# Output tile transposed by VectorE in 32x32 blocks instead of by TensorE

### Which function is being tuned?

```python
h = mab(I, x)                    # softmax(scale * I x^T) x, 32 inducing points
x = mab(x, h)                    # softmax(scale * x h^T) h, [12480, 128]
t = x @ w_in                     # [12480, 2048]
x = (np.maximum(t, 0.0) + alpha * np.minimum(t, 0.0)) @ w_out
u = x @ w_in2                    # [12480, 2048]
out = (u * np.cos(u)) @ w_out2   # [12480, 128]
```

### What was edited?

The transpose moves to VectorE: one instruction reads the tile from PSUM and transposes each 32x32 block within its place, so that partition 32g+k of `out_stage` holds, for each of the 15 blocks b of the tile, the 32 channels of group g of token 32b+k. Four stores, one for every 32 channels, place the blocks in the output, each row of a block being 128 bytes. For tokens to lie in order, `copy_a` now writes the columns of `a_t` in token order, with a stride of four elements. The factor 2 pi moves into the gate product. The two copies and the four TensorE transposes are gone, with their buffer and semaphores; the last product of the next tile still waits for `stage_set`.

```diff
--- before.py
+++ after.py
@@ -67,7 +67,8 @@
 
 
     x_tok = x.rearrange("(t p j) c -> p t (j c)", p=TB, j=J)
-    out_tok = out.rearrange("(i q p j) c -> i q p (j c)", q=2, p=TB, j=J)
+    DB = TILE // 32
+    out_tok = out.rearrange("(i q b k) (g c) -> i q g k b c", q=2, b=DB, k=32, c=32)
 
     ctx = ExitStack()
     with ctx:
@@ -140,8 +141,7 @@
         gate_lo = sb("gate_lo", [128, 2, 2, TILE], F32R)
         y1_hi = sb("y1_hi", [128, 2, TILE], F32R)
         y1_lo = sb("y1_lo", [128, 2, TILE], F32R)
-        y2_t = sb("y2_t", [128, TILE])
-        out_stage = sb("out_stage", [TB, 2, J * C])
+        out_stage = sb("out_stage", [128, 2, TILE])
 
 
         t_ps = ctx.enter_context(nc.psum_tensor("t_ps", [128, 2, 512], F32))
@@ -185,7 +185,7 @@
         u_mm, turns_set, angle_set, sine_set = sem("u_mm"), sem("turns_set"), sem("angle_set"), sem("sine_set")
         gate_set, gate_hi_set, gate_lo_set, y2_mm = sem("gate_set"), sem("gate_hi_set"), sem("gate_lo_set"), sem("y2_mm")
         gate_lo_half = sem("gate_lo_half")
-        y2_sb, y2_tr, stage_set = sem("y2_sb"), sem("y2_tr"), sem("stage_set")
+        stage_set = sem("stage_set")
         stage_free = [sem("stage_free0"), sem("stage_free1")]
 
 
@@ -310,12 +310,14 @@
                 o = At(I, q - 2, 0, 0)
                 if o.exists():
                     sp.wait_ge(stage_set, o.tile(1))
-                    sp.dma_start(out_tok[o.I + (o.q - o.slot) // 2, o.slot], out_stage[:, o.slot, :]
-                                 ).then_inc(stage_free[o.slot], 16)
+                    for g in range(C // 32):
+                        sp.dma_start(out_tok[o.I + (o.q - o.slot) // 2, o.slot, g],
+                                     out_stage[32 * g:32 * g + 32, o.slot].rearrange("k (b c) -> k b c", c=32)
+                                     ).then_inc(stage_free[o.slot], 16)
 
             tiles(sp, tile)
             for s in stage_free:
-                sp.wait_ge(s, 16 + 16 * (NT // 2))
+                sp.wait_ge(s, 64 + 64 * (NT // 2))
 
 
         @block.tensor
@@ -484,12 +486,6 @@
                     transpose_a(n)
                 if c.exists():
                     first_product(1).then_inc(u_mm, 1)
-                o = At(I, q - 2, p, 0)
-                if p == (6 if last_steps(I, q, 0) == NP else 4) and o.exists():
-                    pe.wait_ge(y2_sb, o.tile(1))
-                    for j in range(J):
-                        tr = pe.transpose(y2_ps[0:TB, j * C:(j + 1) * C], y2_t[:, j * TB:(j + 1) * TB], ident[:])
-                    tr.then_inc(y2_tr, 1)
                 a = At(I, q, p, 0)
                 if a.exists():
                     if a.pair == 0:
@@ -641,11 +637,6 @@
                     wait(act, angle_set, c.pairs(-1))
                     act.activation(turns[:, c.ring], u_banks(c), ACT.Identity, bias=0.25
                                    ).then_inc(turns_set, 1)
-                o = At(I, q - 2, p, 0)
-                if p == 4 and o.exists() and drain < 0:
-                    act.wait_ge(y2_tr, o.tile(1))
-                    act.wait_ge(stage_free[o.slot], 16 * (o.I + (o.q - o.slot) // 2 + 1))
-                    act.copy(out_stage[:, o.slot, :], y2_ps[0:TB, :]).then_inc(stage_set, 1)
                 a = At(I, q, p, 0)
                 if a.exists():
                     act.wait_ge(t_mm, a.pairs(1))
@@ -665,11 +656,6 @@
                     if not very_last(g):
                         wait(act, y2_mm, g.pairs(-1))
                     act.activation(halves_of(g)[0], gate_of(g), ACT.Copy).then_inc(gate_hi_set, 1)
-                o = At(I, q, p, LAG_D)
-                if p == 3 and o.exists():
-                    act.wait_ge(y2_mm, o.pairs(1))
-                    wait(act, y2_tr, o.tile())
-                    act.activation(y2_t[:], y2_ps[:, 0:TILE], ACT.Copy, scale=TWO_PI).then_inc(y2_sb, 1)
                 if drain < DRAIN:
                     sine()
                 s = first_steps(I, q, p)
@@ -793,7 +779,8 @@
                 dve.wait_ge(at_tr, n.tile(1))
                 wait(dve, t_mm, n.tile(-NP, NP))
                 wait(dve, y1_mm, n.tile(-NP, NP))
-                dve.tensor_copy(a_t[:, n.slot], at_bank(n)[:, 0:TILE]).then_inc(at_sb, 1)
+                dve.tensor_copy(a_t[:, n.slot].rearrange("k (p j) -> k j p", j=J),
+                                at_bank(n)[:, 0:TILE].rearrange("k (j p) -> k j p", j=J)).then_inc(at_sb, 1)
 
             def point_weights_lo(n):
                 dve.wait_ge(hw_hi_set, n + 1)
@@ -817,6 +804,16 @@
             def step(I, q, p):
                 c = At(I, q, p, LAG_C)
                 drain = last_steps(I, q, p)
+
+                def channels_to_tokens():
+                    o = At(I, q - 2, p, 0)
+                    if o.exists():
+                        dve.wait_ge(y2_mm, o.tile(NP, NP))
+                        dve.wait_ge(stage_free[o.slot], 64 * (o.I + (o.q - o.slot) // 2 + 1))
+                        dve.transpose(out_stage[:, o.slot, :], y2_ps[:, 0:TILE]).then_inc(stage_set, 1)
+
+                if p == (6 if drain >= NP else 4):
+                    channels_to_tokens()
                 if c.exists():
                     dve.wait_ge(turns_set, c.pairs(1))
                     wait(dve, gate_set, c.pairs(-1))
@@ -870,18 +867,14 @@
                     if not very_last(e):
                         wait(dve, gate_hi_set, e.pairs(-1))
                         wait(dve, gate_lo_set, e.pairs(-1))
-                    dve.tensor_tensor(gate_of(e), u_banks(e), angle[:, e.ring], ALU.mult).then_inc(gate_set, 1)
+                    dve.scalar_tensor_tensor(out=gate_of(e), in0=u_banks(e), scalar=TWO_PI, in1=angle[:, e.ring],
+                                             op0=ALU.mult, op1=ALU.mult).then_inc(gate_set, 1)
                 h = At(I, q, p, LAG_G + (drain > DRAIN))
                 if h.exists() and closing(h) and drain != DRAIN + 1:
                     dve.wait_ge(gate_hi_set, h.pairs(1))
                     hi, lo = halves_of(h)
                     dve.tensor_tensor(lo[:, 1], gate_of(h)[:, 1], hi[:, 1], ALU.subtract
                                       ).then_inc(gate_lo_half, 1)
-                o = At(I, q - 2, p, 0)
-                if p == 3 and o.exists() and drain >= 0:
-                    dve.wait_ge(y2_tr, o.tile(1))
-                    dve.wait_ge(stage_free[o.slot], 16 * (o.I + (o.q - o.slot) // 2 + 1))
-                    dve.tensor_copy(out_stage[:, o.slot, :], y2_ps[0:TB, :]).then_inc(stage_set, 1)
                 m = At(I, q + 2, p, 0)
                 if p == 6 and m.exists():
                     hi_of_a(m)
@@ -897,7 +890,7 @@
             pool.affine_select(out=ident[:], in_=ident[:], compare_op=ALU.is_equal, fill=0.0, base=0,
                                pattern=[[-1, 128]], channel_multiplier=1).then_inc(const_set, 1)
             for k in range(2):
-                pool.memset(credit[:, k:k + 1], 0.0).then_inc(stage_free[k], 16)
+                pool.memset(credit[:, k:k + 1], 0.0).then_inc(stage_free[k], 64)
 
             def weights_of_a(n):
                 b = n.tile(0, J)
```

### Where does the old version spend its time?

How to read it: one execution, slowest core, us unless ns; L and a number is a source line. 1 busy time by engine, 2 the same in 40 slices (tenths; PEclk the granted TensorE clock), 3 DMA queues, 4 the chain that set the end, 5 groups by cost and what they waited for, 6 DMA issues and landing times.

```text
span 1029.4 us, 14927 instructions
## 1 busy us (share of the span) xinstructions
PE 998.5 (97%) x4984; PEld 841.0 (82%) x4984; DVE 804.6 (78%) x821; ACT 830.6 (81%) x1008; POOL 519.5 (50%) x274
## 2 busy tenths in 40 slices
PE   6789999999999999999999999999999999999987
PEld 4457888888888888888888888888888888888865
DVE  6766988877877787787778778878877887887775
ACT  3545888888888888888888888888888888888876
POOL 3202445555555555555555545555554555555546
PEclk9889999999999999999999999999999999999999
DMA  9600000000000000000000000000000000000000
GB/s 243 154 18 1 1 10 1 11 11 10 1 10 10 0 10 10 10 0 10 10 0 10 10 10 0 10 10 1 9 10 10 0 10 10 10 0 10 10 10 10
DMA packets 7634, 17.34 MB, mean 17 GB/s; under 512 B 824, under 2 KB 856, under 8 KB 7096
## 3 DMA queue, kind: packets, MB, share of 16 engines
q1 hardware_dynamic: 7416, 16.98, 6.3%
q10 hardware_dynamic: 192, 0.02, 0.0%
HBM read 10.61 MB, written 6.39 MB: 17 GB/s over the span
## 4 chain that ended last, share of the span: by engine, by line
PE 92%; DVE 3%; ACT 2%; issue 1%; POOL 1%; DMA 1%; SPq 0%; ACTq 0%; DVEq 0%; POOLq 0%
PE y_ps L325 17%; PE y_ps L326 17%; PE y_ps L327 17%; PE t_ps L503 8%; PE u_ps L326 8%; PE u_ps L327 8%; PE u_ps L325 8%; PE y_ps L491 1%; PE y_ps L416 1%; PE t_ps L341 1%; PE y_ps L368 1%; POOL gate_lo L944 1%; PE y_ps L528 1%; PE u_ps L352 1%; DMA x_nat<-in_x 1%
## 5 line engine op out<-in xcount | busy, mean ns | idle before, releaser
L944 POOL TENSOR_TENSOR gate_lo<-gate,gate_hi 128x960 fp32r<-128x960 f32 x207 | 468.2, 2262 | 427.7 <-ACT gate_hi L667 427.7
L873 DVE TENSOR_TENSOR gate<-u_ps,angle 128x960 f32<-128x960 f32 x205 | 236.9, 1156 | 99.0 <-ACT angle L636 98.7
L642 ACT ACTIVATE turns<-u_ps 128x960 int32<-128x960 f32 x206 | 200.3, 972 | 128.2 <-PE u_ps L327 128.2
L823 DVE SCALAR_TENSOR_TENSOR angle<-turns,u_ps 128x960 f32<-128x960 int32 x206 | 237.5, 1153 | 77.7 <-ACT turns L642 74.3
L840 DVE SCALAR_TENSOR_TENSOR relu_lo<-t_ps,relu_hi 128x960 fp32r<-128x960 f32 x204 | 234.8, 1151 | 4.5 <-ACT relu_hi L653 4.4
L636 ACT ACTIVATE angle<-angle 128x960 f32<-128x960 f32 x208 | 209.1, 1006 | 0.7 <-DVE angle L823 0.6
L667 ACT ACTIVATE gate_hi<-gate 128x960 fp32r<-128x960 f32 x207 | 208.8, 1009 | 0.8 <-PE y_ps L327 0.5
L653 ACT ACTIVATE relu_hi<-t_ps 128x960 fp32r<-128x960 f32 x204 | 198.0, 971 | 5.3 <-PE t_ps L503 5.3
L325 PE MATMUL y_ps<-gate_hi,wo_hi 128*128 128x480 f32 x414 | 157.1, 379 | 5.1 <-POOL gate_lo L944 4.3
L325 PE MATMUL u_ps<-y_hi,wi_hi 128*128 128x480 f32 x412 | 157.8, 383 | 1.6 <-DVE gate L873 1.6
L325 PE MATMUL y_ps<-relu_hi,wo_hi 128*128 128x480 f32 x418 | 158.7, 380 | 0.2
(11 more groups left out here) (133 smaller groups left out, 920.8 us busy)
## 6 DMA issues: line engine op xcount, KB each, us to landing
out<-out_stage SPq DMA_DIRECT2D x26, 240.0 KB, 2.4
x_nat<-in_x SPq DMA_DIRECT2D x12, 480.0 KB, 18.9
wo<-in_moe_w_out SPq DMA_DIRECT2D x1, 1024.0 KB, 13.0
w_raw<-in_moe_w_in SPq DMA_DIRECT2D x1, 1024.0 KB, 23.1
wi<-in_moe_w_in SPq DMA_DIRECT2D x1, 1024.0 KB, 19.6
w_raw<-in_moe_w_out SPq DMA_DIRECT2D x1, 1024.0 KB, 4.8
x_nat<-in_x SPq DMA_DIRECT2D x2, 240.0 KB, 3.4
ind<-in_inducing ACTq DMA_DIRECT2D x1, 16.0 KB, 2.8
```

Of the source, the lines that this page charges most:

```text
L642: act.activation(turns[:, c.ring], u_banks(c), ACT.Identity, bias=0.25).then_inc(turns_set, 1)
L823: dve.scalar_tensor_tensor(out=angle[:, c.ring], in0=turns[:, c.ring], scalar=0.25, in1=u_banks(c), op0=ALU.subtract, op1=ALU.subtract).th ...
L873: dve.tensor_tensor(gate_of(e), u_banks(e), angle[:, e.ring], ALU.mult).then_inc(gate_set, 1)
L944: pool.tensor_tensor(lo[:, 0:n], gate_of(g)[:, 0:n], hi[:, 0:n], ALU.subtract).then_inc(gate_lo_set, 1)
```

### How long did it take before?

| | |
|---|---|
| measured time, median of 3 | 1031.69 us (1031.28 to 1032.45) |
| span of the profiled execution | 1029.4 us |
| TensorE matmul busy | 998.5 us, 97% of the span |
| VectorE / ScalarE / GpSimd busy | 78% / 81% / 50% |
| VectorE busy between 500 and 600 us | 80.69 us of 100 |
| angle product on VectorE (line 823, mean) | 1153 ns |
| first copy (line 672) / second copy (line 648) on ScalarE, mean | 572 ns / 587 ns |
| store of one tile | 240 KB, 328 to 382 ns on SyncE's queue, 2.4 us from issue to landing |
| granted TensorE clock, 140 to 980 us | 1.00 of full speed |

### What was expected?

TensorE, busy 97% of the span, was taken to bound the kernel where the change acts. -10.6 (transposes) - 1.3 (shorter end) + 3.5 (stores) = -8.4 us gave 1023.3 us, range 1019.5 to 1028.

### What happened to the run time?

The kernel needs nearly the same time, 0.26% less.

The changed kernel takes 1030.55 us, median of 16 runs (1027.85 to 1032.88); the kernel before, run beside it, 1032.99 us (1031.07 to 1034.81). The ratio is 0.9974, 95% interval 0.9966 to 0.9982: faster, but by 2.4 us and not by the 8.4 us forecast, and 1030.55 lies above the range.

The account below looks back on a forecast made before the run.

Parts of the forecast that it names:

- one instruction more per tile: VectorE, each tile: the added PSUM transpose was costed at 0.66 to 0.8 us, from a 128x480 cast taking 0.66 us.
- a busy share of 80% for VectorE: VectorE's queue: being 80% busy, it was said to have room for the added transpose.
- The saving on TensorE: TensorE, 24 undisturbed tiles: removing four output transposes saves 0.44 us a tile, 10.6 us in all.
- The transpose fitted: VectorE, mid-kernel: the transpose would end 2.6 to 2.8 us into the step, before TensorE overwrites its bank at 3.0.
- The strongest way to the other side: PSUM transpose over 1.5 us stalls TensorE; at 2.2 us each, about 1041 us; chance of slower 0.08.
- The 2 pi in the gate product: VectorE's gate product: the added scalar costs nothing, as angle, of the same form, takes 1.15 us.
- The end: After the last tile: 1.3 us saved between PSUM and the store's issue, 3.5 us added for the four stores.
- The bound of 43 ns per small packet: Final stores: under 43 ns per small packet, 120 pieces per DMA engine, so up to 5 us plus fixed latency.
- The drain: Two tiles at the kernel's end: the last was counted with the end's terms, the other as saving nothing.

### Why was the prediction too large a gain?

**The main cause.** The change removes TensorE work worth 10.5 us and gives back about 8 us in another place. To bring tokens into order it lets `copy_a` on VectorE write `a_t` with a stride of four fp32 elements. That copy takes 1.02 us instead of 0.66, and TensorE waits for it in each tile: 21 waits, 9.1 us, between 200 and 960 us, where it did not wait for it before. With a contiguous write and the rest of the change kept, which leaves the tokens of a tile in another order, the kernel took 1021.05 us, ratio 0.9892 to the kernel before, against 0.9974 for the change as made. The kernel before with the strided write alone, which changes the order of tokens too, took 1040.87 us beside 1033.11, ratio 1.0077. The same reordering with the stride on the PSUM read and a contiguous write took 1021.12 us, ratio 0.9886.

**The step that failed.** The forecast said that VectorE gets one instruction more per tile and costed only that one. The diff also changes the access pattern of an instruction already there, and the forecast left it out of the sum, at a price of nothing. Two things made it dear. The copy got 0.37 us longer. And it is a hand-over between two pieces of TensorE work: TensorE transposes the attention weights into a bank, VectorE copies them out, and TensorE's next linear product (`y_ps<-a_t,lin`, one matmul per tile) overwrites that bank. Before, the weights of that product were loaded from 525.82 us on, 0.05 us after the copy's end at 525.77, and its matmul started at 526.00, with no idle time; a busy share of 80% for VectorE says nothing about such a place. Per tile the stretch grew from 1.71 to 2.02 us.

The Trainium skill bears on this price in "Vector Engine (DVE) Microarchitecture Reference", section 5.2: a port to SBUF streams at full rate only when its elements come in runs of at least two adjacent 4-byte words that start on an 8-byte boundary. Its table, taken with a program of two sources, gives 1.71 ns per column for a destination that hops 4 KiB at every element and 2.50 to 2.51 for one that steps 24 words, against 1.054 contiguous. Times 480 columns those would be estimates of 0.31 and 0.7 us more. The trace agrees in kind and lies between the two: 0.37 us more for a step of 16 bytes, 0.77 ns per column.

**The saving on TensorE was right.** The forecast took 0.44 us per tile for the four output transposes, from steps of 4.78 and 4.34 us. With the stride of the copy on the read and the rest of the change kept, the linear products of 24 tiles lie 945.5 - 133.3 = 812.2 us apart (23 tiles' distance), against 955.0 - 132.3 = 822.7 before: 10.5 us, 0.46 per tile. In the change as made they lie 955.3 - 135.7 = 819.6 us apart, so 0.32 of the 0.46 us are lost again.

**The transpose fitted, as forecast.** It takes 0.673 us against 0.66 to 0.8 forecast, and nothing waited for it in mid-kernel. The forecast had it end 2.6 to 2.8 us into its step, before TensorE overwrites the bank at 3.0; in the step from 539.68 us on it ended 2.56 us in, and the bank was overwritten at 3.04. The strongest way to the other side, a slow PSUM transpose that holds TensorE up, did not occur. Its price of 1041 us was too low by its own terms: a transpose of 2.2 us behind a gate product that ends at 1.96 us would end at 4.16, 1.1 us past 3.04, and 25 x 1.1 on top of the forecast's 1023.3 make about 1051 us, as the 0.44 us saved are in those 1023.3 already. The 2 pi in the gate product cost nothing (1155 ns instead of 1156).

**The end was mis-sized.** The forecast had 1.3 us saved between PSUM and the store's issue, and 2.04 - 0.71 = 1.33 was measured. It added 3.5 us for the four stores with 128-byte rows; from the first issue to the end it is 3.8 us instead of 2.9, so 0.9. The bound of 43 ns per small packet came from a share rounded to 0.0%, and a bound was used as if it were a duration. The rows' length cost nothing that shows: from the start of the last issue to the end it is 2.4 us with four stores of 128-byte rows and 2.4 us with one store of 1,920-byte rows. What cost time is that the fourth issue starts 1.4 us after the first. Two errors of the forecast so went opposite ways: without the stride on the written side the change gains some 11.8 us (ratio 0.9886), more than the 8.4 forecast.

**The drain was counted as nothing.** The drain is what is left once the last tile has had its linear product. From that matmul to the last one of the layers it took 68.3 us in the changed kernel's trace instead of 69.0 in that of the kernel before, 0.8 us less, with the granted clock at 1.00 in both. That gain is not steady: in the three variants of the changed kernel (contiguous write, stride on the read, one store) the granted clock was 0.83 to 0.88 in one stretch of 10 us of the drain, and the same part took 69.3 to 69.8 us. In the 10 us before the fall TensorE was busy for 72 to 73%, but so it was in the changed kernel, where the clock stayed. Why it fell in some traces and not in others is not shown.

**The sum as it came out.** From the first to the last linear product, 25 tiles apart, -2.8 us and after it -1.2 (the end and the drain), that is -4.0; from the first copy to the first linear product it is 29.7 us instead of 29.0, so +0.7. That makes -3.3 us beside -2.4 in the medians, and -2.5 without the 0.8 of the drain. The profiled changed run reached its first copy at 68.6 us instead of 66.3, in code that the change leaves as it was; the clock granted to TensorE between 20 and 30 us was 0.81 instead of 0.88. In the traces of the four variants the first copy starts between 66.0 and 68.5 us, the latter in the kernel before with the strided write alone. No run tells whether that difference belongs to the change, so it stays open.

### What carries over to other kernels?

When a change moves data another way, read its diff for every access pattern that it alters, and not only for the instructions that it adds or removes; a copy whose written side gets a stride has to be costed anew. Where a copy stands between two pieces of the bounding engine's work, compare its end in the timeline with the start of the instruction that waits for it, which need not be one that reads what it writes: here 0.05 us lay between them, and 0.37 us more on the copy became 0.32 us more per tile. If a reordering copy from PSUM to SBUF is needed, let it write contiguously and put the stride on the read, which cost nothing here.

### What the hardware did that was not expected

- A 128x480 fp32 cast from PSUM on VectorE took 1.02 us when it wrote every fourth element (16-byte step) and read in runs of 120, and 0.66 us when it wrote contiguously and read PSUM with a step of 480 bytes, the same as with no stride at all.
- A [128, 480] fp32 transpose in 32x32 blocks out of PSUM took 0.673 us, hardly more than a plain cast of that size.
- Four stores of 60 KB in 128-byte rows landed 1.8 us each after their issue (median), where one store of 240 KB in 2 KB rows took 2.4 us and one of 240 KB in 1,920-byte rows 2.0 us. The four, issued one behind the other over 1.93 us, ended the kernel 3.8 us after the first issue and 2.4 us after the fourth, as long as after the one store of 1,920-byte rows.
